# VectorE masks unit 3 of a pair before it copies the scores of unit 4

## Chip, cores and metric
One core of one Trainium2 chip. The metric is the device time of one execution in microseconds (us). The kernel before was timed three times; every time below is from these runs or from one further, profiled execution.

## What is computed
Three parts follow each other. Attention over 4 batches of 8 heads (576 tokens, 64 channels a head), with scores more than tau below the row's maximum left out:

```python
scores = scale * np.matmul(q, k.transpose(0, 1, 3, 2))
thresh = np.max(scores, axis=-1, keepdims=True) - tau
scores = np.where(scores >= thresh, scores, -1000000000.0)
scores = scores - np.max(scores, axis=-1, keepdims=True)
attn = np.exp(scores)
attn = attn / (np.sum(attn, axis=-1, keepdims=True) + 1e-09)
return np.matmul(attn, v).astype(np.float32)
```

Its output, as x of 4 x 576 x 512, goes through a block that mixes tokens (576 to 256 to 576) and channels (512 to 1536 to 512), and then through one with an input projection to 1024 channels, a convolution over three tokens, a sigmoid gate and an output projection. All is in fp32; the large products are made of three products of rounded parts.

## The kernel before
**Pairs, units, steps.** The 32 heads are worked in 16 pairs (k = 0 to 15). A pair has five units: units 0 to 3 are 128 query rows of both heads each, and unit 4, the mixed one, holds the last 64 rows of both heads in one tile of 128. So units 0 to 3 have two halves (one for each head), and unit 4 has one. A unit takes this way:
- TensorE computes its scores into PSUM (`scores`; L999 for units 0 to 3, eight matmuls; L1004 for unit 4, four matmuls).
- VectorE copies each half to SBUF as `negs`, scaled and negated, and gets the row's extreme in the same instruction (`copy_out`, L841, 128x576).
- ScalarE takes the exponentials (`exp_unit`, L591, one for each half) and then the thresholds (L594).
- VectorE multiplies the exponentials by the comparison with the threshold and sums the row (`mask`, L858, one for each half).
- TensorE transposes the result (`turn_probs`, L1025 for units 0 to 3, L1034 for unit 4; the keys' tails by `turn_tails`, L1079), ScalarE drains it (L608 and others), and TensorE multiplies with v.

**Order.** The order on each engine is written out by hand. A pair's body has five steps, s = 0 to 4. In step s TensorE issues the scores of unit s + 2, ScalarE its exponentials, VectorE its copy and then the masks of unit s + 1, and TensorE turns unit s. Units past 4 belong to the next pair. The third step is s = 2: there VectorE copies unit 4 and masks unit 3. Pairs 0 to 3 and 14 to 15 are written out; pairs 4 to 13 run in a hardware loop of two pairs an iteration.

**Beside it.** The previous pair's output is turned, normalised (`normalise`, L881, on VectorE in step 3; L662 on ScalarE in step 2), split into rounded parts on GpSimd (L440, L471), and mixed over tokens: a hidden part in odd pairs from 3 on (L1146) and an output part in even pairs from 4 on (L1175). GpSimd also splits weights (L447, L454, L483) in the early pairs and adds partial results (L498).

**What waits for what around the change.**
- `scores` of unit 0 of the next pair waits until VectorE has copied all halves up to unit 4, since it overwrites all four score banks.
- `exp_unit` of unit 4 waits for the copy of unit 4.
- `copy_out` of a unit waits for the masks of the unit two before it, whose `negs` slot it takes.
- `mask` of unit 3 waits for the exponentials and thresholds of unit 3, and for the turned tails of unit 1 (L1079 of step 1), after which its `prob` slot is free. ScalarE's first drain of step 2 (`drain_out`, L641) waits for the same transpose.
- `turn_probs` of unit 3 waits for the masks of unit 3.

After the 16 pairs come the channel mixing (L1203, L1218) and the last block (L1318, L1303).

Of the kernel before, what the change touches and what calls it, by code (L numbers as in the profile page):

```python
# [25 lines left out]
def build(nc, qk_in, v_in, tau, w_tok1, w_tok2, w_ch1, w_ch2, w_in, conv_w, w_out, out):  # L26
# [168 lines left out]
    with ctx:  # L195
# [118 lines left out]
        def tiles_to(g, t):  # L314

            return TILES * g + min(2 * t, TILES)

        def slot_of(k, t):

            return (NT * k + t) % 2  # L320
# [501 lines left out]
        def _(dve):  # L822
# [9 lines left out]
            def copy_out(unit):  # L832

                g, k, t = unit
                i = slot_of(k, t)
                if NT * k + t >= 2:
                    before = (g, t - 1) if t >= 1 else (g - 1, FULL)
                    dve.wait_ge(mask_done, tiles_to(*before))
                dve.wait_ge(s_done, NT * g + t + 1)
                for h in range(2 if t < FULL else 1):  # L840
                    nc.vector.tensor_scalar(negs[:, i, h, :].rearrange("p (c s) -> p c s", c=2), raw_of[h], neg_scale[:, 0:1], None, ALU.mult, ALU.min,  # L841
                                            accum_out=neg_max[:, i, h:h + 1]).then_inc(max_done, 1)

            def mask(unit):

                g, k, t = unit
                i = slot_of(k, t)
                if NT * k + t >= 2:
                    if t == 1:
                        dve.wait_ge(t_done, NT * g)  # L850
                    else:
                        dve.wait_ge(tail_turned, FULL * g + max(t - 1, 0))
                if t == 0 and k >= 1:
                    dve.wait_ge(sum_done, g)
                dve.wait_ge(thr_done, NT * g + t + 1)
                for h in range(2 if t < FULL else 1):
                    dve.wait_ge(exp_done, tiles_to(g, t) + h + 1)
                    nc.vector.scalar_tensor_tensor(out=prob[:, i, h * S:(h + 1) * S], in0=negs[:, i, h, :],  # L858
                                                   scalar=thresh[:, i, h:h + 1], in1=exps[i][:, h, :],
                                                   op0=ALU.is_le, op1=ALU.mult,  # L860
                                                   accum_out=rowsum[:, 2 * t + h:2 * t + h + 1]).then_inc(mask_done, 1)

            def add_to_sums(at):

                dve.wait_ge(mask_done, TILES * (at.g + 1))
                nc.vector.tensor_scalar(rowsum_pos[:, :], rowsum[:, :], 1e-9, None, ALU.add).then_inc(sum_done, 1)

            def invert_sums(at):

                dve.wait_ge(sum_done, at.g + 1)  # L870
                nc.vector.reciprocal(rinv[at.par][:, :], rowsum_pos[:, :]).then_inc(inv_done, 1)

            def normalise(pair, k):

                dve.wait_ge(xa_done, pair + 1)
                dve.wait_ge(inv_done, pair + 1)
                if k >= 1:
                    dve.wait_ge(x_split, pair)
                    dve.wait_ge(xt_done, pair)
                halves = 2 * FULL  # L880
                nc.vector.tensor_tensor(x32[:, 0:FULL, :].rearrange("p t (h c) -> p (t h) c", h=2),  # L881
                                        out_t[:, :].rearrange("p (n c) -> p n c", c=D),
                                        rinv[k % 2][:, 0:halves].unsqueeze(2).broadcast_to([P, halves, D]), ALU.mult) \
                    .then_inc(x_done, 1)

            def split_first_u():
                dve.wait_ge(pv_done, PAIRS)
                for i in range(2):
                    k = slice(i * KM // 2, (i + 1) * KM // 2)
                    dve.wait_ge(u_hi_first, i + 1)  # L890
                    nc.vector.tensor_tensor(ul[0][:, k, :], uy[:, 0, k, 0:CHUNK], uh[0][:, k, :].bitcast(F32), ALU.subtract) \
                        .then_inc(u_lo_first, 1)
# [6 lines left out]
            def body(at):  # L899
                for s in range(NT):  # L900
                    two, one = at.unit(s + 2), at.unit(s + 1)
                    if two:
                        copy_out(two)
                    if s == 4 and at.units:
                        invert_sums(at)
                    if one:
                        mask(one)
                    if s == 1 and at.k == PAIRS:
                        split_first_u()
                    if s == 3 and at.pv:  # L910
                        normalise(at.g - 1, at.k - 1)
                    if s == 3 and at.units:
                        add_to_sums(at)

            bodies(dve, body)


# [455 lines left out]
```

## Time and profile before

| | us |
|---|---|
| three runs | 848.22, 849.97, 850.17 |
| median | 849.97 |
| profiled execution, its own time | 850.66 |
| its span, first to last instruction | 848.9 |
| busy TensorE | 824.3 (97% of the span) |
| busy VectorE | 422.5 (50%) |
| busy ScalarE | 412.5 (49%) |
| busy GpSimd | 265.7 (31%) |

Busy times are over the whole span. The 16 pairs take the first 320 us or so; there VectorE and ScalarE are busy for some 70 to 80% of each slice of the profile, and after it far less. A busy TensorE is not one at its peak, since its matmuls overlap in the records. The mean granted clock of TensorE was 0.997 of full speed.

### The profile page before, as it was taken

What the parts mean: (1) busy time and instruction counts of PE and PEld (TensorE: products, weight loads), DVE (VectorE), ACT (ScalarE), POOL (GpSimd) and SP (SyncE); (2) the same over time, 40 slices, a digit from 0 to 9 for tenths busy, and PEclk for the clock granted to TensorE, in tenths of its full rate; (3) what the DMA queues carried; (4) which work ended last, traced back from release to release, by engine and by line L of the source; (5) the groups of instructions that cost most, each with busy time, mean ns of one, the idle gap of its engine ahead of it and who ended that gap; (6) DMA issues with size and microseconds to landing.
All of it is one profiled execution on the core that took longest, in us unless ns stands there. A gap on an engine that the chain in (4) does not pass through costs nothing.

```text
span 848.9 us, 15131 instructions
## 1 busy us (share of the span) xinstructions
PE 824.3 (97%) x5656; PEld 669.5 (79%) x5656; DVE 422.5 (50%) x829; ACT 412.5 (49%) x914; POOL 265.7 (31%) x202
## 2 busy tenths in 40 slices
PE   8999999999999998899999999999999999999998
PEld 4666776767777766788888888888899989898996
DVE  6897878787877774501211211211214819156380
ACT  4887887877878785211211201211114737355461
POOL 0062415142332323470200100120291726428170
PEclk9999999999999999999999999999999999999999
DMA  9311111111111114000000000000320010100101
GB/s 266 111 48 47 48 48 46 46 46 46 46 46 46 50 16 149 1 1 0 1 1 1 0 1 1 1 0 1 128 71 2 1 51 1 45 17 0 49 0 62
DMA packets 20906, 32.70 MB, mean 39 GB/s; under 512 B 4416, under 2 KB 11136, under 8 KB 20864
## 3 DMA queue, kind: packets, MB, share of 16 engines
q1 hardware_dynamic: 20864, 32.13, 11.7%
q8 instruction: 28, 0.46, 0.2%
q14 instruction: 14, 0.11, 0.0%
HBM read 27.41 MB, written 4.72 MB: 38 GB/s over the span
## 4 chain that ended last, share of the span: by engine, by line
PE 84%; DVE 6%; ACT 6%; issue 3%; POOL 0%; ACTq 0%; DVEq 0%; POOLq 0%
PE score L1203 17%; PE score L1318 12%; PE score L999 5%; PE out_t L1218 4%; PE turn_y L1218 4%; PE mixed L1218 4%; PE turn_x L1218 4%; DVE prob L858 4%; PE out_t L1303 4%; PE out_t L1094 4%; PE mixed L1146 3%; PE mixed L1094 3%; PE turn_y L1303 3%; PE mixed L1303 3%; PE turn_x L1303 3%
## 5 line engine op out<-in xcount | busy, mean ns | idle before, releaser
L921 DVE SCALAR_TENSOR_TENSOR h<-score,h 128x512 fp32r<-128x512 f32 (+1 forms) x60 | 38.3, 638 | 243.5 <-ACT h L693 243.5
L693 ACT ACTIVATE h<-score 128x512 fp32r<-128x512 f32 (+1 forms) x60 | 33.3, 555 | 250.5 <-PE score L1203 250.5
L841 DVE TENSOR_SCALAR_CACHE_REDUCE negs<-score,neg_scale 128x576 f32<-128x576 f32 x144 | 112.7, 816 | 58.7 <-PE score L999 34.0
L858 DVE SCALAR_TENSOR_TENSOR prob<-negs,thresh,exps 128x576 f32<-128x576 f32 x144 | 134.2, 964 | 0.3 <-ACT thresh L594 0.3
L591 ACT ACTIVATE exps<-negs,neg_max 128x576 f32<-128x576 f32 x144 | 104.6, 772 | 1.9 <-DVE negs L841 1.5
L999 PE MATMUL score<-qk 64*128 64x288 f32 x512 | 85.5, 434 | 1.6 <-DVE negs L841 1.0
L1203 PE MATMUL score<-uh,w1h 128*128 128x512 f32 (+1 forms) x240 | 86.9, 368 | 0.0
L1203 PE MATMUL score<-uh,w1l 128*128 128x512 f32 (+1 forms) x240 | 86.8, 368 | 0.0
L1203 PE MATMUL score<-ul,w1h 128*128 128x512 f32 (+1 forms) x240 | 86.8, 368 | 0.0
L559 POOL TENSOR_TENSOR zl<-z,zh 128x512 fp32r<-128x512 f32 x32 | 54.2, 1694 | 98.7 <-ACT zh_t L779 98.7
L999 PEld LDWEIGHTS score<-qk 64*128 64x128 f32 x512 | 46.9, 188 | 28.0 <-issue 13.1
L506 POOL TENSOR_TENSOR ul<-uy,uh 128x256 fp32r<-128x256 f32 (+6 forms) x7 | 16.7, 2402 | 161.7 <-ACT uh L680 161.7
L961 DVE SCALAR_TENSOR_TENSOR conv<-hpad,cw,conv 128x576 f32<-128x576 f32 x32 | 27.2, 850 | 77.4 <-ACT conv L792 77.3
L1025 PEld LDWEIGHTS turn_x<-ident,prob 64*128 64x128 f32 x512 | 41.4, 139 | 22.1 <-issue 16.4
L608 ACT ACTIVATE probT<-turn_x 128x512 f32<-128x512 f32 x64 | 38.2, 596 | 41.0 <-PE turn_y L1025 40.3
L1318 PE MATMUL score<-yl,wih 128*128 128x288 f32 x256 | 54.9, 296 | 0.0
L1318 PE MATMUL score<-yh,wil 128*128 128x288 f32 x256 | 54.8, 296 | 0.0
L1318 PE MATMUL score<-yh,wih 128*128 128x288 f32 x256 | 54.8, 296 | 0.0
L1025 PE MATMUL turn_x<-ident,prob 64*128 64x64 f32 x512 | 46.8, 225 | 6.4 <-DVE prob L858 4.3
L490 POOL TENSOR_TENSOR h1l<-h1f,h1h 128x256 fp32r<-128x256 f32 x16 | 11.7, 728 | 127.7 <-ACT h1f L651 127.7
L1203 PEld LDWEIGHTS score<-uh,w1l 128*128 128x128 f32 x240 | 45.3, 189 | 7.6
L1203 PEld LDWEIGHTS score<-ul,w1h 128*128 128x128 f32 x240 | 45.3, 189 | 7.6
(184 smaller groups left out, 2010.0 us busy)
## 6 DMA issues: line engine op xcount, KB each, us to landing
qk<-in_qk SPq DMA_DIRECT2D x16, 640.0 KB, 3.9
vm<-in_v SPq DMA_DIRECT2D x16, 320.0 KB, 4.2
result<-ostage SPq DMA_DIRECT2D x16, 256.0 KB, 2.1
w1f<-in_moe_w_ch SPq DMA_DIRECT2D x4, 768.0 KB, 10.8
w2f<-in_moe_w_ch SPq DMA_DIRECT2D x4, 768.0 KB, 7.4
wif<-in_moe_w_in SPq DMA_DIRECT2D x1, 2048.0 KB, 7.8
wof<-in_moe_w_out SPq DMA_DIRECT2D x8, 256.0 KB, 2.6
wt2f<-in_moe_w_tok SPq DMA_DIRECT2D x1, 576.0 KB, 9.4
```

The source lines that it names most:

```text
L559: nc.gpsimd.tensor_tensor(zl[:, t, :], z32[:, t % 2, 0:MAIN], zh[:, t, :].bitcast(F32), ALU.subtract)
L591: nc.scalar.activation(exps[i][:, h, :], negs[:, i, h, :], ACT.Exp, bias=neg_max[:, i, h:h + 1], scale=-1.0).then_inc(exp_done, 1)
L841: nc.vector.tensor_scalar(negs[:, i, h, :].rearrange("p (c s) -> p c s", c=2), raw_of[h], neg_scale[:, 0:1], None, ALU.mult, ALU.min, accu ...
L858: nc.vector.scalar_tensor_tensor(out=prob[:, i, h * S:(h + 1) * S], in0=negs[:, i, h, :], scalar=thresh[:, i, h:h + 1], in1=exps[i][:, h, ...
L921: nc.vector.scalar_tensor_tensor(out=h3[:, n % RING, 1, 0:w], in0=hidden_banks[n % 4][:, 0:w], scalar=0.0, in1=h3[:, n % RING, 0, 0:w].bit ...
L999: mm = nc.tensor.matmul(score[:, 2 * h + c, 0:HALF], qT[par][rows, t * P:(t + 1) * P], kT[par][rows, halves[c]])
L1025: mm = nc.tensor.transpose(turn[r][:, to:to + D], prob[rows, i, k_at:k_at + P], ident[rows, rows])
L1094: nc.tensor.matmul(bank[mine, 0:HALF], vm[par][:, kt, mine], probT[par][:, h, kt, c * HALF:(c + 1) * HALF], start=(kt == 0), stop=False, s ...
L1203: mm = nc.tensor.matmul(hidden_banks[n % 4][:, 0:w], wt[:, c, kt, :], x[:, kt, 0:w], start=(i == 0), stop=(i == 3 * KM - 1))
L1218: mm = nc.tensor.matmul(sum_banks[mt][:, 0:w], wt[:, c, o:o + P], h3[:, n % RING, part, 0:w], start=(c == 0 and i == 0), stop=(c == KC - 1 ...
L1303: mm = nc.tensor.matmul(bank, z, wt[:, kt, :], start=(kt == 0 and n == 0), stop=(kt == KF - 1 and n == 2))
L1318: mm = nc.tensor.matmul(in_banks[c % 2][:, i, 0:HALF], wt[:, kt, c * P:(c + 1) * P], y[:, kt, i * HALF:(i + 1) * HALF], start=(n == 0), st ...
```

## The change
In step s = 2 the masks of unit 3 are issued before the copy of unit 4 instead of after it. In every other step the order stays. No instruction is added or taken away, on any engine.

```diff
             def body(at):
                 for s in range(NT):
                     two, one = at.unit(s + 2), at.unit(s + 1)
+                    if one and s == 2:
+                        mask(one)
                     if two:
                         copy_out(two)
                     if s == 4 and at.units:
                         invert_sums(at)
-                    if one:
+                    if one and s != 2:
                         mask(one)
                     if s == 1 and at.k == PAIRS:
                         split_first_u()
```

## Rows read from the trace of the kernel before

**Rows 1.** The page's chain that ended last: shares of the span by engine.
```profile
PE 84%; DVE 6%; ACT 6%; issue 3%; POOL 0%; ACTq 0%; DVEq 0%; POOLq 0%
```

**Rows 2.** The page's costliest groups: the copies and the masks; busy, mean ns | idle before.
```profile
L841 DVE TENSOR_SCALAR_CACHE_REDUCE negs<-score,neg_scale 128x576 f32<-128x576 f32 x144 | 112.7, 816 | 58.7 <-PE score L999 34.0
L858 DVE SCALAR_TENSOR_TENSOR prob<-negs,thresh,exps 128x576 f32<-128x576 f32 x144 | 134.2, 964 | 0.3 <-ACT thresh L594 0.3
```

**Rows 3.** Chain in order of time, pairs 0 to 2: start us, us, what.
```profile
21.25 1.49 DVE prob L858 x4
...
38.59 1.49 DVE prob L858 x4
...
56.80 1.49 DVE prob L858 x4
```

**Rows 4.** Timeline of pair 0, step 2, by engine: start us, us, what.
```profile
20.42 0.82 DVE L841 TENSOR_SCALAR_CACHE_REDUCE negs<-score,neg_scale 128x576 f32<-128x576 f32 x1
...
22.76 0.82 DVE L841 TENSOR_SCALAR_CACHE_REDUCE negs<-score,neg_scale 128x576 f32<-128x576 f32 x1
...
20.25 0.29 ACT L594 ACTIVATE thresh<-neg_max,tau_pos 128x2 f32<-128x2 f32 x1
...
21.39 1.24 PE L999 MATMUL score<-qk 64*128 64x288 f32 x8
```

**Rows 5.** Timeline of pair 1, step 2 (in brackets: idle before, released by).
```profile
36.75 0.41 ACT L641 ACTIVATE oT<-out_t 128x288 f32<-128x288 f32 x1 [0.83 <-PE out_t L1079]
...
37.76 0.82 DVE L841 TENSOR_SCALAR_CACHE_REDUCE negs<-score,neg_scale 128x576 f32<-128x576 f32 x1 [1.78 <-PE score L1004]
```

**Rows 6.** Timeline of pair 2, end of step 1 and step 2, VectorE and GpSimd.
```profile
53.85 1.58 DVE L858 SCALAR_TENSOR_TENSOR prob<-negs,thresh,exps 128x576 f32<-128x576 f32 x1
...
55.98 0.82 DVE L841 TENSOR_SCALAR_CACHE_REDUCE negs<-score,neg_scale 128x576 f32<-128x576 f32 x1 [0.54 <-PE score L1004]
...
54.95 1.60 POOL L483 TENSOR_TENSOR w1l<-w1f,w1h 128x512 fp32r<-128x512 f32 x1
```

**Rows 7.** Timeline of a mask beside a split of GpSimd, first step of a pair.
```profile
209.69 2.09 DVE L858 SCALAR_TENSOR_TENSOR prob<-negs,thresh,exps 128x576 f32<-128x576 f32 x1
...
209.30 1.87 POOL L471 TENSOR_TENSOR xl<-x,xh 128x640 fp32r<-128x640 f32 x1
```

**Rows 8.** Timeline of an even pair of the loop, step 2 and start of step 3.
```profile
215.88 0.41 ACT L641 ACTIVATE oT<-out_t 128x288 f32<-128x288 f32 x1 [0.85 <-PE out_t L1079]
...
216.78 0.82 DVE L841 TENSOR_SCALAR_CACHE_REDUCE negs<-score,neg_scale 128x576 f32<-128x576 f32 x1 [1.30 <-PE score L1004]
...
218.40 0.78 ACT L591 ACTIVATE exps<-negs,neg_max 128x576 f32<-128x576 f32 x1
...
218.48 1.24 PE L999 MATMUL score<-qk 64*128 64x288 f32 x8
...
220.22 0.33 PE L1079 MATMUL mixed<-ident,prob 128*128 128x128 f32 x1
```

**Rows 9.** Timeline of an odd pair of the loop, the same places.
```profile
235.40 0.41 ACT L641 ACTIVATE oT<-out_t 128x288 f32<-128x288 f32 x1 [0.80 <-PE out_t L1079]
...
236.34 0.82 DVE L841 TENSOR_SCALAR_CACHE_REDUCE negs<-score,neg_scale 128x576 f32<-128x576 f32 x1 [1.78 <-PE score L1004]
...
237.25 1.24 PE L999 MATMUL score<-qk 64*128 64x288 f32 x8
...
237.96 0.78 ACT L591 ACTIVATE exps<-negs,neg_max 128x576 f32<-128x576 f32 x1
...
239.49 0.33 PE L1079 MATMUL mixed<-ident,prob 128*128 128x128 f32 x1 [0.23 <-ACT x L662]
...
239.64 0.59 ACT L608 ACTIVATE probT<-turn_x 128x512 f32<-128x512 f32 x1
```

**Rows 10.** Windows in pair 3: busy us of PE, PEld, DVE, ACT, POOL; PEclk; DMA.
```profile
62.80:66.20 3.40, 2.28 (x26) 1.45 (x25) 3.36 (x8) 2.35 (x6) 3.32 (x3) 1.00 0.00 0
66.20:69.60 3.40, 3.40 (x16) 1.71 (x16) 3.40 (x7) 2.59 (x5) 3.08 (x3) 0.50 0.00 0
```

## The prediction
> **What bounds the kernel now.** I read the page's chain first, because the shares of busy time say little here: the change touches only the first part, the 16 pairs. TensorE holds 84% of the chain over the whole span, VectorE and ScalarE 6% each [rows 1]. The page's groups then give the size of what is moved: a mask lasts 0.96 us in the mean, a copy 0.82 us, and VectorE stood idle for 58.7 us before its copies, 34.0 us of it waiting for scores [rows 2]. So over most pairs VectorE has time to spare, and a mask could be slid into such a wait for nothing. Whether that helps or hurts is read where it happens: the chain in order of time, stage by stage, and beside it the timeline of each engine in step 2.
>
> There the pairs fall in two kinds. In pairs 0 to 2 the chain runs through the masks of unit 3 themselves: 1.49 us for the two of them, three times [rows 3]. VectorE issues copy 4, mask 3, mask 3, copy 0 of the next pair, with no hole. While it masks, TensorE makes the scores of the next unit 0 (1.24 us in pair 0 [rows 4]); the masks hide this round trip. From pair 3 on, the chain goes in step 2 through ScalarE and TensorE, and VectorE waits (1.30 us in an even pair, 1.78 us in an odd one) for unit 4's scores before it copies them [rows 8, 9].
>
> **The change, step by step.** It adds no work. The two masks of unit 3 come first and occupy VectorE for 1.48 us from issue to issue (half of 1.49, rounded, for each [rows 3]). The copy of unit 4 comes behind them, so the next scores come later, and nothing lies between that copy and the copy of the next unit 0: VectorE waits for the round trip openly. The slip of the next unit 0 is what I add up.
>
> *Pair 0.* Before, the copy of unit 4 starts at 20.42, ends at 21.24, scores start at 21.39 (0.15 later) and end at 22.63, and the next copy starts at 22.76 (0.13 later) [rows 4]. After: the thresholds of unit 3 end at 20.54 [rows 4]; with some 0.04 us for the wait, an estimate, the masks start at 20.58, the copy at 22.06, it ends at 22.88, the scores run from 23.03 to 24.27, and the next copy starts at 24.40: **+1.64**. Bounds: were the masks free to start at 20.42, +1.48; with 0.1 us more of waiting, +1.74.
>
> *Pair 1.* The masks can't start before the tails of unit 1 are turned, which ScalarE's drain at 36.75 also waited for [rows 5]. So masks at 36.75, copy at 38.23 in place of 37.76 [rows 5]: **+0.47**. The masks fill part of the 1.78 us of idle time; the rest of them pushes the copy. Scores and next copy slip by as much, since the round trip takes 0.15 + 1.24 + 0.13 us as in pair 0. Bounds: 0.4 to 0.6.
>
> *Pair 2.* VectorE is free at about 55.36 (the mask at 53.85 takes 1.58, and the next one issues some 0.07 before its end, as 0.82 us masks do at a pitch of 0.745) [rows 3, 6]. But GpSimd's L483 runs from 54.95 to 56.55 [rows 6]. What that does to a mask is seen elsewhere [rows 7]: a mask from 209.69 to 211.78 beside L471, which ended at 211.17; it took 2.09 instead of 0.82 us and ended 0.61 us after GpSimd. Applied here: the first mask ends at 56.55 + 0.61 = 57.16, the second issues at 57.09, the copy at 57.83 in place of 55.98: **+1.85**. Were there no such block, the copy would start at 55.36 + 1.48 = 56.84, +0.86. These are the bounds, and I take the upper, because the nearest row shows a block of just this kind. Before, the masks of unit 3 came after L483 had ended, and that cover is lost.
>
> The Trainium skill, "SBUF — State Buffer", section "Who interferes with whom", has VectorE and GpSimd share one pair of SBUF ports: a VectorE instruction with two SBUF inputs, as the mask is, contends with GpSimd, and issue order decides who is held up. L483 was issued first, so by that rule the mask is blocked (sum 3.96); if the mask went first, the sum would be about 2.97. It also says that a VectorE instruction with at most one SBUF input, as the copy is, does not contend outside certain modes: this speaks against putting masks rather than the copy there. Rows 7 agree for the mask.
>
> *Even pairs of the loop.* Masks from 215.88, copy from 217.36 to 218.18, in place of 216.78 to 217.60. ScalarE wants it at 218.40, TensorE at 218.48 [rows 8]: 0.22 and 0.30 us are left. Cost 0; what hides the slip is TensorE's L1175 work and ScalarE's drains. If the cover were 0.3 us short, each even pair would pay about that.
>
> *Odd pairs of the loop.* Masks from 235.40, copy from 236.88 to 237.70 in place of 236.34 to 237.16. ScalarE's exponentials want it at 237.96. TensorE's scores, which followed the copy by 0.09 us, go from 237.25 to 237.79: +0.54. From scores to the next L1079 TensorE needs 1.74 us when nothing is waited for (218.48 to 220.22), so it comes at 239.53, against 239.49 before, when it waited for ScalarE; and ScalarE's drain of the turned unit 3 starts at 239.64, held by ScalarE's own queue [rows 8, 9]. So 0.00 to 0.04 us is lost, six pairs (3, 5 to 13), at most 0.2 in all. Pair 14 is like the even ones; pair 15 has no next scores to delay. The next copy, later by 0.2 to 0.3 us, falls in VectorE's idle time [rows 2].
>
> **Sum.** 1.64 + 0.47 + 1.85 = 3.96 us, 4.0 with a trace of the odd pairs. All later work hangs on the chain, so I expect it to arrive at the end whole. The profiled execution took 850.66 us with a span of 848.9, 0.7 us above the median of 849.97; its 4 us put on the median give **854.0**.
>
> **Rivals.**
> - *The clock falls once more* (0.20). Before, after a stretch of 3.40 us in which TensorE was busy for 2.28, the granted clock was 0.50 (1.2 instead of 2.4 GHz) for the next 3.40 us [rows 10]. The change makes TensorE wait 1.6 us more in pair 0 and 1.9 us more in pair 2, in one go each. Half speed for the 3.4 us of that stretch costs up to 1.7 us. One more fall gives 855.7, two 857.4; and the fall there now may shift or go, 852.3. The Trainium skill, "TensorE: Matmul & The Clock Gate", section "What's actually happening", ties the clock to how busy the engine has been recently; by that rule an added wait makes a fall likelier, and the one in rows 10 agrees.
> - *No block by GpSimd in pair 2, or part of a slip absorbed* (0.12): 3.0 us, 853.0.
> - *The slips are absorbed* (0.10): TensorE catches up in pairs 1 to 3, where it has holes for VectorE. Against it: the chain runs through these masks. 850 to 851.
> - *The margins of the loop pairs are too thin* (0.06): 0.22 us to ScalarE and 0.04 to TensorE. If each of 12 pairs pays 0.3 us, 3.6 us more: 857.6.
> - *Faster* (0.04). The masks fill the 1.30 and 1.78 us in which VectorE waits [rows 8, 9]. It decides from the point where VectorE's copy of the next unit 0, or the turning of unit 3, sets the end of a loop pair. Then up to about 1.5 us in each of 13 pairs, 20 us, could be had; if only a fifth is, 4 us less the 4.0 lost early, and all above it is a gain: 840 to 847. Against it: in rows 8 and 9 both engines that follow are held by others.
>
> **Numbers.** The forecast itself, 853.2 to 854.8, has 0.48. The range reaches down to the case without the block or with one fall fewer and up to two falls more: 851.2 to 857.5, leaving out the absorbed and the faster case and most of the thin margins. About 0.3%, 2.5 us, is what a measurement of this kernel can tell from no change. Slower by more: forecast, clock, no block, thin margins, 0.84, less 0.02 for the low end of them, 0.82. Within it: 0.13. Faster: 0.05.
>
> **What would show it.** In the profile after, in pairs 0 to 2: masks of unit 3 at 20.6, then idle time of VectorE of about 1.4 us before each copy of the next unit 0, released by L999; a mask of about 1.8 us in pair 2 beside L483; pair 3 begins 4.0 us later than before. From there on the two traces keep that distance, and a loop of two pairs takes as long as before. The prediction is wrong if the distance shrinks in pairs 1 to 3, if it grows in each loop pair (drain or exponentials of ScalarE then wait for L841), or if the clock's low stretches differ in number.

## The result, and the profile after

The changed kernel took 854.78 us in the median of 6 runs (853.97 to 856.05), the kernel before 849.84 us (848.22 to 850.53): ratio 1.0061, interval 1.0051 to 1.0071. That is slower by 4.3 to 6.0 us, where 854.0 us and a range of 851.2 to 857.5 were forecast.

The page of the changed kernel; its chain by engine first, then the groups of masks and copies, and the two whose waits for the copy L841 grew. Line numbers in the rows of VectorE and ScalarE shown here stay, those of TensorE go up by two; in the kernels of the experiments they go up by one to four.

```profile
PE 84%; DVE 7%; ACT 5%; issue 4%; POOL 0%; DVEq 0%; ACTq 0%; POOLq 0%
...
L858 DVE SCALAR_TENSOR_TENSOR prob<-negs,thresh,exps 128x576 f32<-128x576 f32 x144 | 135.3, 972 | 10.6 <-PE out_t L1081 9.0
L841 DVE TENSOR_SCALAR_CACHE_REDUCE negs<-score,neg_scale 128x576 f32<-128x576 f32 x144 | 112.6, 816 | 50.8 <-PE score L1001 49.9
L591 ACT ACTIVATE exps<-negs,neg_max 128x576 f32<-128x576 f32 x144 | 104.6, 772 | 3.8 <-DVE negs L841 3.4
L1001 PE MATMUL score<-qk 64*128 64x288 f32 x512 | 86.3, 434 | 8.7 <-DVE negs L841 8.5
```

Against [rows 2]: the masks now wait 10.6 us, 9.0 of it for the turned tails; of the copies' idle time 49.9 us is waiting for L1001, against 34.0 for L999. In total VectorE's waits hardly changed (50.8 + 10.6 = 61.4 us, against 58.7 + 0.3 = 59.0). What matters is the last row: TensorE's scores stood idle for 8.7 us, 8.5 of it for VectorE's copy. The group for L999 had 1.6 us there before, 1.0 of it for L841. Of the 8.5 us, 4.3 are the scores behind unit 4 in pairs 0, 1 and 2 (1.82, 0.51 and 1.94 us), and 3.0 are waits of 0.50 us in six odd pairs from 3 on, which cost nothing, as shown below; most of the rest was there before.

The chain in order of time, pairs 0 to 2. The same places as in [rows 3] now have a score row, because nothing covers it:

```profile
21.17 0.82 DVE prob L858 x3
21.99 0.75 DVE negs L841 x2
22.88 1.25 PE score L1001 x8
...
38.17 1.00 DVE prob L858 x3
39.65 0.09 DVE prob L858
39.74 0.75 DVE negs L841 x2
40.62 1.25 PE score L1001 x8
...
59.00 0.82 DVE prob L858 x3
59.81 0.75 DVE negs L841 x2
60.70 1.25 PE score L1001 x8
```

The timeline of the changed kernel, VectorE in pairs 0 and 1, then VectorE and GpSimd in pair 2, answers to [rows 4, 5, 6]:

```profile
20.42 0.82 DVE L858 SCALAR_TENSOR_TENSOR prob<-negs,thresh,exps 128x576 f32<-128x576 f32 x1 [0.25 <-issue]
...
21.91 0.81 DVE L841 TENSOR_SCALAR_CACHE_REDUCE negs<-score,neg_scale 128x576 f32<-128x576 f32 x1
...
24.25 0.82 DVE L841 TENSOR_SCALAR_CACHE_REDUCE negs<-score,neg_scale 128x576 f32<-128x576 f32 x1 [1.52 <-PE score L1001]
...
38.17 0.82 DVE L858 SCALAR_TENSOR_TENSOR prob<-negs,thresh,exps 128x576 f32<-128x576 f32 x1 [0.71 <-PE out_t L1081]
...
39.65 0.82 DVE L841 TENSOR_SCALAR_CACHE_REDUCE negs<-score,neg_scale 128x576 f32<-128x576 f32 x1
...
41.99 0.82 DVE L841 TENSOR_SCALAR_CACHE_REDUCE negs<-score,neg_scale 128x576 f32<-128x576 f32 x1 [1.52 <-PE score L1001]
...
57.25 1.82 DVE L858 SCALAR_TENSOR_TENSOR prob<-negs,thresh,exps 128x576 f32<-128x576 f32 x1
59.00 0.81 DVE L858 SCALAR_TENSOR_TENSOR prob<-negs,thresh,exps 128x576 f32<-128x576 f32 x1
59.74 0.81 DVE L841 TENSOR_SCALAR_CACHE_REDUCE negs<-score,neg_scale 128x576 f32<-128x576 f32 x1
62.07 0.82 DVE L841 TENSOR_SCALAR_CACHE_REDUCE negs<-score,neg_scale 128x576 f32<-128x576 f32 x1 [1.52 <-PE score L1001]
...
56.84 1.60 POOL L483 TENSOR_TENSOR w1l<-w1f,w1h 128x512 fp32r<-128x512 f32 x1
```

Three times VectorE waits 1.52 us between the copy of unit 4 and the next copy. The blocked mask runs 57.25 to 59.07; L483 ended at 58.44, 0.63 us earlier. How far each pair's first copy (unit 0) stands behind the same copy of the kernel before, from the two timelines:

| first copy of pair | before | after | shift |
|---|---|---|---|
| 0 | 8.29 | 8.08 | -0.21 |
| 1 | 22.76 | 24.25 | +1.49 |
| 2 | 40.10 | 41.99 | +1.89 |
| 3 | 58.32 | 62.07 | +3.75 |
| 5 | 99.50 | 102.90 | +3.40 |
| 13 | 259.86 | 263.24 | +3.38 |
| 15 | 300.03 | 303.42 | +3.39 |

Between pairs 0, 1, 2 and 3 the shift grows by 1.70, 0.40 and 1.86 us, 3.96 in all; these are called the steps below. From pair 5 on nothing is added. The spans differ by 852.2 - 848.9 = 3.3 us. Between pair 3 and pair 5 some 0.35 us comes back: both traces have one stretch at half clock in pair 3, but at 66.2 us before and at 69.0 us after, beside other work. (Such a stretch, in which the granted clock is 0.50, is called a low stretch or a fall of the clock below.)

Windows of the changed kernel, columns as in [rows 10]:

```profile
65.60:69.00 3.40, 2.65 (x18) 1.33 (x16) 3.40 (x8) 2.85 (x8) 3.17 (x4) 1.00 0.02 5
69.00:72.40 3.40, 2.92 (x20) 1.85 (x22) 3.36 (x9) 2.19 (x4) 3.32 (x3) 0.50 0.00 0
```

In the second of these windows TensorE is busy for 2.92 us, not for all of it as in [rows 10], so less of its work was slowed.

An odd pair of the loop (VectorE, TensorE, ScalarE), against [rows 9]:

```profile
238.84 0.82 DVE L858 SCALAR_TENSOR_TENSOR prob<-negs,thresh,exps 128x576 f32<-128x576 f32 x1 [0.89 <-PE out_t L1081]
...
240.32 0.82 DVE L841 TENSOR_SCALAR_CACHE_REDUCE negs<-score,neg_scale 128x576 f32<-128x576 f32 x1
...
241.20 1.24 PE L1001 MATMUL score<-qk 64*128 64x288 f32 x8 [0.50 <-DVE negs L841]
...
242.87 0.33 PE L1081 MATMUL mixed<-ident,prob 128*128 128x128 f32 x1
...
243.01 0.59 ACT L608 ACTIVATE probT<-turn_x 128x512 f32<-128x512 f32 x1
```

All comes 3.4 us later here. The copy comes 3.98 us later and the scores 3.95, 0.55 us more than the rest; L1081 is back at 3.38, ScalarE's drain at 3.37. The slip lives for 1.7 us and ends in a wait for ScalarE that was there before.

### The profile page after: what moved, and what is told of

The parts are those of the page before. It is cut to its first block, busy times and chain, and to the rows that moved or that the text cites. A ratio compares the mean times of both kernels' runs of the same rounds, so it can differ in the third digit from the quotient of the medians.

```text
span 852.2 us, 15131 instructions
## 1 busy us (share of the span) xinstructions
PE 822.2 (96%) x5656; PEld 669.1 (79%) x5656; DVE 423.5 (50%) x829; ACT 413.1 (48%) x914; POOL 265.7 (31%) x202
## 4 chain that ended last, share of the span: by engine, by line
PE 84%; DVE 7%; ACT 5%; issue 4%; POOL 0%; DVEq 0%; ACTq 0%; POOLq 0%
PE score L1205 17%; PE score L1320 12%; PE score L1001 6%; PE out_t L1220 4%; PE turn_y L1220 4%; PE mixed L1220 4%; PE turn_x L1220 4%; DVE prob L858 4%; PE out_t L1305 4%; PE out_t L1096 3%; PE mixed L1148 3%; PE mixed L1096 3%; PE turn_y L1305 3%; PE mixed L1305 3%; PE turn_x L1305 3%
## 5 line engine op out<-in xcount | busy, mean ns | idle before, releaser
L858 DVE SCALAR_TENSOR_TENSOR prob<-negs,thresh,exps 128x576 f32<-128x576 f32 x144 | 135.3, 972 | 10.6 <-PE out_t L1081 9.0
L841 DVE TENSOR_SCALAR_CACHE_REDUCE negs<-score,neg_scale 128x576 f32<-128x576 f32 x144 | 112.6, 816 | 50.8 <-PE score L1001 49.9
L1001 PE MATMUL score<-qk 64*128 64x288 f32 x512 | 86.3, 434 | 8.7 <-DVE negs L841 8.5
L1001 PEld LDWEIGHTS score<-qk 64*128 64x128 f32 x512 | 47.5, 188 | 35.9 <-issue 17.5
L1205 PEld LDWEIGHTS score<-uh,w1h 128*128 128x128 f32 x240 | 45.1, 188 | 7.4
```

The lines of the kernel that those rows point to most:

```text
L1001: mm = nc.tensor.matmul(score[:, 2 * h + c, 0:HALF], qT[par][rows, t * P:(t + 1) * P], kT[par][rows, halves[c]])
L1205: mm = nc.tensor.matmul(hidden_banks[n % 4][:, 0:w], wt[:, c, kt, :], x[:, kt, 0:w], start=(i == 0), stop=(i == 3 * KM - 1))
```

## The experiments

Eleven experiments, two of them repeats of the kernel before and of the changed kernel, all beside runs of the kernel before on the same chip. Each run also gives its span and mean clock. One stretch of 3.4 us at half clock in 850 us takes about 0.002 off the mean. The 65 runs of the kernel before on three chips show what goes with it: 26 had 0.999 and a median span of 847.0 us, 29 had 0.997 and 848.3 us (848.1 to 848.6 on the three chips), five 0.995 and 849.8 us. So medians move by a microsecond with the luck of the clock, and below spans are compared at the same clock where the question is finer than that. Shifts are those of the first copies, as in the table above, counted from the first copy of pair 0.

**Which pairs: `early_pairs` and `late_pairs`.**

```diff
+                    early = s == 2 and at.k < 3      # late_pairs: at.k >= 3
+                    if one and early:
+                        mask(one)
                     if two:
                         copy_out(two)
...
-                    if one:
+                    if one and not early:
                         mask(one)
```

> The new order in pairs 0, 1 and 2 alone. Theory (all of the cost is made in pairs 0 to 2, 1.64 + 0.47 + 1.85 us): span 852.2 to 852.4 with one low stretch of the clock, as the changed kernel; 4 to 5 us over the kernel before in the median. Rival (each loop pair pays a little and the early ones less): clearly less than the changed kernel, 1 to 3 us over.

> The new order in pairs 3 to 15 alone. Theory: no difference from the kernel before that can be measured, within 0.3 us of span, since ScalarE and TensorE want the copy 0.2 to 0.3 us after its new end. Rival (thin margins): 1 to 3.6 us more. Rival (the masks fill idle time of VectorE): less than before.

`early_pairs`: 855.68 us, ratio 1.0075 (1.0062 to 1.0088). Its steps in the trace are 1.69, 0.40 and 1.84 us. The span and the 4 to 5 us that I gave were too low: the median is 6.5 us over that of the kernel before, and spans go from 852.9 us at a clock of 0.996 to 855.1 in the profiled execution. That one has three low stretches, at 61.6, 71.9 and 324.5 us; against the kernel before, with its one stretch in pair 3, the first two add 1.4 us to the shift between pairs 3 and 5, and from pair 5 to pair 15 the shift of the first copies stays within 0.1 us. `late_pairs`: 849.92 us, ratio 1.0001 (0.9992 to 1.0010); 848.3 us at 0.997 and 847.0 at 0.999, as the kernel before on this chip (848.1 and 847.0). All of the cost is made in pairs 0 to 2. In the other 13 the masks do fill idle time of VectorE, as this odd pair of `late_pairs` shows (VectorE), and that buys nothing:

```profile
235.26 0.82 DVE L858 SCALAR_TENSOR_TENSOR prob<-negs,thresh,exps 128x576 f32<-128x576 f32 x1 [0.89 <-PE out_t L1082]
236.01 0.81 DVE L858 SCALAR_TENSOR_TENSOR prob<-negs,thresh,exps 128x576 f32<-128x576 f32 x1
236.75 0.82 DVE L841 TENSOR_SCALAR_CACHE_REDUCE negs<-score,neg_scale 128x576 f32<-128x576 f32 x1
238.92 0.82 DVE L841 TENSOR_SCALAR_CACHE_REDUCE negs<-score,neg_scale 128x576 f32<-128x576 f32 x1 [1.34 <-PE score L1002]
```

The wait of 1.78 us before the copy [rows 9] became 0.89 us before the masks and 1.34 us before the next copy.

**Pair 0 alone: `pair0`** (`early = s == 2 and at.k == 0`, else as above).

> The new order in pair 0 alone, one look. Theory: masks start when the thresholds are there, VectorE then idles for 1.5 us between the copy of unit 4 and the next copy, which comes 1.64 to 1.7 us later measured from the first copy; all of it is still there in pair 3. Rival (a slip is absorbed in pairs 1 to 3): under 1 us is left in pair 3, after a low stretch of the clock is allowed for.

One run, 851.7 us, span 849.9. The copy of unit 4 comes 1.69 us later. The next copy comes 2.63 us later, since a low stretch began at 22.8 us and the scores ran in it; its windows, the one before the fall and the one after:

```profile
19.40:22.80 3.40, 1.26 (x19) 0.90 (x21) 2.88 (x8) 2.33 (x7) 0.00 (x0) 1.00 1.24 299
22.80:26.20 3.40, 3.40 (x26) 2.66 (x26) 1.21 (x3) 1.39 (x4) 0.00 (x0) 0.50 0.66 229
```

So the slip of 1.69 is there, and the fall costs 0.94 us more. At the first copy of pair 3 all of it is left (2.61 us). After pair 3 it is 1.5, because the low stretch that the profiled kernel before had there is missing, and that one was worth 1.1 us: `same_again`, without it, gains 1.11 us on that kernel in pair 3.

**Pair 2 alone, with and without GpSimd beside it: `pair2`, `pool_before`, `pool_pair2`.** `pair2` has the new order for at.k == 2 only. `pool_before` is the kernel before with GpSimd's first weight split moved behind its other splits of pair 2, and `pool_pair2` has both edits.

```diff
                 if k == 2:
                     for kt in range(KT):
                         split_weight(wt2h[:, kt, :], wt2l[:, kt, :], wt2f[:, kt, :], wt_split)
-                if k % 2 == 1 and k < 2 * W1_EARLY:
+                    split_w1(0, True)
+                if k % 2 == 1 and 1 < k < 2 * W1_EARLY:
                     split_w1(g // 2, k == 1)
```

> The new order in pair 2 alone. Theory (the first mask waits for GpSimd's split L483 to end): the mask takes 1.8 us, the copy of unit 4 and all later work come 1.85 us later. Rival (no block): a mask of 0.82 us and 0.86 us.

> The kernel before, with GpSimd's split of the first weight chunk (L447, L483 at 53.3 to 56.6 us) moved one pair later, behind its other splits of pair 2; same work. Theory: the mask before step 2 of pair 2 takes 0.8 instead of 1.6 us, but the copy of unit 4 there still waits for TensorE's scores, so the copy comes at the same time and the end is as before, within 0.3 us. Rival (the mask was on the path): 0.5 us or more less.

> As the run beside it, with the new order in pair 2 alone. Theory (block by GpSimd makes 1.4 us of pair 2's 1.86 us; without it the masks start when the tails are turned, as in pair 1): masks of 0.82 us each and the copy 0.47 us later than in the run beside it. Rival (the mask is slow there for another reason): 1.8 us for the first mask and 1.86 us.

`pair2`: 852.26 us, ratio 1.0029 (1.0020 to 1.0038), shift 1.86 us. `pool_before`: 849.83 us, ratio 1.0005 (0.9995 to 1.0015), and its copy of unit 4 in pair 2 stands where it was (shift -0.01). `pool_pair2`: 849.44 us, ratio 1.0004 (0.9995 to 1.0014); at a clock of 0.999 its median span is 847.6 us, against 847.05 for `pool_before`, in whose trace the mask before step 2 of pair 2 takes 0.81 us in place of 1.58 (expected: 0.8). VectorE in pair 2, first of `pair2`, then of `pool_pair2`:

```profile
54.68 1.81 DVE L858 SCALAR_TENSOR_TENSOR prob<-negs,thresh,exps 128x576 f32<-128x576 f32 x1
56.42 0.81 DVE L858 SCALAR_TENSOR_TENSOR prob<-negs,thresh,exps 128x576 f32<-128x576 f32 x1
57.16 0.80 DVE L841 TENSOR_SCALAR_CACHE_REDUCE negs<-score,neg_scale 128x576 f32<-128x576 f32 x1
```

```profile
54.53 0.82 DVE L859 SCALAR_TENSOR_TENSOR prob<-negs,thresh,exps 128x576 f32<-128x576 f32 x1 [0.26 <-PE out_t L1083]
55.27 0.82 DVE L859 SCALAR_TENSOR_TENSOR prob<-negs,thresh,exps 128x576 f32<-128x576 f32 x1
56.01 0.81 DVE L842 TENSOR_SCALAR_CACHE_REDUCE negs<-score,neg_scale 128x576 f32<-128x576 f32 x1
```

Without the split beside it, the first mask takes 0.82 us and pair 2 costs 0.41 us against `pool_before` (expected: 0.47), as pair 1 does. The same edit of VectorE's order costs 1.9 or 0.4 us, by what GpSimd does at that time.

**One mask ahead: `one_mask`.** The edit is given against the kernel before, shortened: `mask` takes the halves as a second argument, and the masks at their old place are left out in step 2.

```diff
+                    if one and s == 2:
+                        mask(one, (0,))      # first half only
                     if two:
                         copy_out(two)
+                    if one and s == 2:
+                        mask(one, (1,))
```

> Only the first mask of unit 3 goes ahead of the copy of unit 4, the second stays behind it, in all pairs. Theory (the copy slips by what the masks ahead of it don't find in idle time, and the round trip to the next copy is 2.34 us in any case): pair 0 +0.9 us, pair 1 0, pair 2 +1.1 us (the one mask still meets GpSimd's split), loop pairs 0; 2.0 us in all, and fewer low stretches than the changed kernel. Rival (what counts is that nothing covers the round trip behind the copy, so one mask there halves every term): 0.8 + 0.2 + 0.9.

852.35 us, ratio 1.0023 (1.0014 to 1.0032). The steps are 0.96, 0.00 and 1.10 us: the theory's, not half of each. Low clocks are fewer too, as expected (table below). VectorE in pair 0:

```profile
20.17 0.82 DVE L858 SCALAR_TENSOR_TENSOR prob<-negs,thresh,exps 128x576 f32<-128x576 f32 x1 [0.26 <-issue]
20.91 0.81 DVE L841 TENSOR_SCALAR_CACHE_REDUCE negs<-score,neg_scale 128x576 f32<-128x576 f32 x1
21.65 0.81 DVE L858 SCALAR_TENSOR_TENSOR prob<-negs,thresh,exps 128x576 f32<-128x576 f32 x1
23.25 0.82 DVE L841 TENSOR_SCALAR_CACHE_REDUCE negs<-score,neg_scale 128x576 f32<-128x576 f32 x1 [0.78 <-PE score L1003]
```

From the copy of unit 4 to the next copy it is 2.34 us with one mask between, 2.34 with none (21.91 to 24.25 above) and 2.34 with two (20.42 to 22.76 [rows 4]). The round trip through TensorE sets it; what costs is whatever puts the copy off.

**The clock: `same_again`, `after_again`, `filled`, `filled6`.** The first two are the kernel before and the changed kernel again. The others give TensorE something to do in the two long waits that the change makes; results of these matmuls are used by nothing.

```diff
                 for s in range(NT):
                     two = at.unit(s + 2)
+                    if s == 3 and k in (0, 2):
+                        pe.wait_ge(max_done, tiles_to(g, FULL))
+                        for _ in range(6):           # filled: 13
+                            nc.tensor.matmul(score[:, 2, 0:P], ident[:, :], ident[:, :])
                     if two:
                         scores(two)
```

> The kernel before, unchanged, run as the others are, to see the span and the mean granted clock of each execution. If the clock's low stretches come by chance in this kernel too, some executions show 0.997 or 0.999 and spans of 846.5 to 849; the changed kernel showed 0.997, 0.995 and 0.993 with spans of 852.2, 853.0 and up to 854.2. Theory: never under 0.995 here. Rival (the clock has nothing to do with the change): the same mix of clocks as in the changed kernel.

> The changed kernel, unchanged, beside the others on one chip. Theory: about 4.0 us over the kernel before at the same number of low stretches (847.0 at a clock of 0.999, so 851.0 there), and more low stretches than before: most executions at 0.993 to 0.997, spans of 852 to 854.5. Rival (clock mix as before): spans of 851.0 to 852.5 in all.

> The changed kernel, with 13 further 128x128 matmuls of TensorE in pairs 0 and 2 ahead of the scores of the next unit 0, into a score bank that is free and is overwritten by those scores; their results are used by nothing. They take about 1.4 us of the waits of 1.83 and 1.95 us. Theory (the added waits make the clock fall more often): mean clock 0.997 or above in every execution, spans of 852.2 to 852.5, median about 0.8 us under that of the changed kernel. Rival (the falls have other causes): clocks of 0.995 and 0.993 as before and the same median, 4.9 us over the kernel before.

> The changed kernel with 6 matmuls in place of 13 in each of the two waits: each is two passes of 0.12 us in the trace of the run with 13, so 6 take 1.4 us and end before the scores may start (13 took 3.07 us and pushed them by about 1.0 us). Theory (the added waits bring further low stretches of the clock): mean clock 0.997 to 1.0, spans of 850.9 to 852.5, median 1 us or more under the changed kernel on the same chip. Rival (falls are independent of the waits): the same clocks and the same median as the changed kernel.

| kernel | runs | mean of the clocks | lowest | runs under 0.997 | median us |
|---|---|---|---|---|---|
| before, three chips | 65 | 0.998 | 0.995 | 5 | 848.89 to 850.25 |
| same_again | 12 | 0.998 | 0.995 | 1 | 849.71 |
| late_pairs | 11 | 0.998 | 0.997 | 0 | 849.92 |
| pool_pair2 | 11 | 0.999 | 0.997 | 0 | 849.44 |
| pool_before | 11 | 0.998 | 0.995 | 1 | 849.83 |
| one_mask | 11 | 0.997 | 0.995 | 2 | 852.35 |
| pair2 | 11 | 0.996 | 0.995 | 5 | 852.26 |
| changed kernel | 6 | 0.995 | 0.993 | 4 | 854.78 |
| after_again | 5 | 0.996 | 0.993 | 4 | 854.90 |
| early_pairs | 5 | 0.993 | 0.991 | 5 | 855.68 |
| filled | 5 | 0.998 | 0.997 | 0 | 855.74 |
| filled6 | 5 | 0.998 | 0.997 | 0 | 854.11 |

So low clocks are rare without a long added wait of TensorE, come in about half of the runs with the one of pair 2, and in most runs with both.

`after_again` has a ratio of 1.0051 (1.0037 to 1.0064), `filled6` 1.0040 (1.0026 to 1.0054) and `filled` 1.0076 (1.0063 to 1.0089). In `filled` my 13 matmuls were 26 passes and took 3.07 us, TensorE's scores came too late by 1.0 us in pair 0, and its median says nothing about the clock; its clocks do. In `filled6` TensorE, in pair 0, ended the fill in time and still waited for VectorE:

```profile
20.45 1.50 PE L1234 MATMUL score<-ident 128*128 128x128 f32 x12
22.44 1.24 PE L1001 MATMUL score<-qk 64*128 64x288 f32 x8 [0.48 <-DVE negs L841]
```

Its steps are 1.70, 0.41 and 1.85 us, so the change itself costs the same 3.96 us, and its clocks are those of the kernel before. Its median is 0.8 us below that of the changed kernel on the same chip, where I expected 1 us or more; that fits a low stretch less, though the two intervals overlap. In `same_again` the kernel before never fell under 0.995, as expected; that value came up once, with a span of 850.2 us, above the 846.5 to 849 that I gave.

The traces show where the falls are, which the means can't. In `after_again` one begins at 23.15 us, behind the added wait of pair 0, as in `pair0`; in `early_pairs` one begins at 61.6 us, behind the added wait of pair 2. The windows before and after each fall, first of `after_again`, then of `early_pairs`:

```profile
19.75:23.15 3.40, 1.35 (x15) 1.10 (x17) 2.38 (x8) 2.33 (x7) 0.00 (x0) 1.00 1.19 292
23.15:26.55 3.40, 3.40 (x26) 2.68 (x24) 2.17 (x5) 1.86 (x6) 0.00 (x0) 0.50 0.69 235
...
58.20:61.60 3.40, 1.48 (x16) 1.14 (x17) 2.04 (x6) 2.27 (x6) 0.00 (x0) 1.00 0.85 285
61.60:65.00 3.40, 3.40 (x28) 2.67 (x26) 2.99 (x8) 3.04 (x7) 0.15 (x1) 0.50 0.01 4
```

Such a wait does not always bring a fall: in the profiled changed kernel TensorE was busy for 1.19 of the 3.40 us before 22.8 us, and the clock stayed at 1.00. And not every fall stands behind an added wait. `after_again`, `early_pairs`, `pair2`, `one_mask` and `filled6` each have one that begins between 320.1 and 324.5 us, where the 16 pairs end, and `filled` has one at 28.9 us. Against `same_again`, whose trace has no low stretch among the pairs or there, the fall at the end of the pairs costs 1.3 to 1.6 us (the difference of the spans, less the shift at pair 15). Why falls come there in these traces and not in the others is open.

## Why the prediction was right, point by point

- **Pair 0, +1.64:** 1.70. The masks began 0.08 us after the thresholds' end (20.34 to 20.42), where I had estimated 0.04, and that is most of the difference; the two masks also took 1.49 us from issue to issue (20.42 to 21.91), not 1.48. `one_mask` and `pair0` give the mechanism alone: the copy is put off, the round trip of 2.34 us stays.
- **Pair 1, +0.47:** 0.40. The masks began when the tails were turned, as said, but 0.06 us before ScalarE's drain (38.17 against 38.23), whose start I had taken for theirs.
- **Pair 2, +1.85:** 1.86. The upper bound was the right one. That the three terms add up to 3.96 us in the forecast and in the traces alike is partly luck: they were off by 0.06, -0.07 and 0.01 us. `pool_pair2` shows the block by its absence. By the Trainium skill, "SBUF — State Buffer", section "Who interferes with whom", the mask with its two SBUF inputs is held up by the GpSimd instruction that was issued first, and the copy is not; the traces agree, with 1.82 us for the mask and 0.81 to 0.82 us for every copy of the kernels before and after. One of them, at 55.98 us [rows 6], ran beside L483.
- **Loop pairs, 0:** shown by `late_pairs`. The margins of 0.22 to 0.30 us held. The next copy after an odd pair comes 0.3 us later, as forecast, in idle time.
- **Slips arrive whole:** shown as far as pair 15 for the first copies, less 0.35 us for the other place of the low stretch. `filled6` and `same_again`, whose traces have no low stretch among the pairs, show it without that: counted from the first copy of pair 0, 3.94 us at pair 5 and 3.82 at pair 15.
- **854.0 against 854.78:** measured from median to median the change costs 4.9 us, where 4.0 were forecast; the step that fell short is the one that left the clock as it was. I gave one more fall a chance of 0.20 and up to 1.7 us. That was too low a chance: the profiled execution had no fall more and took 854.02 us, but four of the six runs had a clock of 0.995 or 0.993 with spans of 852.9 to 854.2 us. That the low stretches differ in number was one of my own signs that the prediction is wrong, and in these runs it came true. The price was about right or too high, by the place: 0.94 us behind the wait of pair 0 in `pair0`, 0.74 in `after_again` (at pair 3 its shift against `same_again` is 4.70 us, less the 3.96), 1.3 to 1.6 at the end of the pairs. That the new waits bring falls is supported, not proved, by `filled` and `filled6`, 10 runs without a clock under 0.997, against 11 of the changed kernel with 8 under it, and by `pair2` with 5 of 11 against none of 11 for `pool_pair2`.
- **At an equal clock** of 0.997 the profiled pair differs by 3.3 us, but 848.9 us is the longest span of the kernel before at that clock. The three runs of the changed kernel at 0.997 all have 852.2 us, against 848.3 in the median of the 29, which is 3.9 us (3.6 to 4.1 by the chip that one compares with). So the sum of 3.96 stands in the spans as well as in the traces, and what is left of the 4.9 us goes with the lower clocks.
- **The chances:** those of forecast, clock, no block and thin margins add up to 0.86, not to the 0.84 given. Nothing here hangs on it.

What stays open: what decides whether one of the two waits of 1.8 and 1.95 us brings a fall in a given run, what brings the one at the end of the pairs, and why `early_pairs` had lower clocks than the changed kernel in its five runs, which were on another chip than those of `after_again`. No version here beats the kernel before: the new order has nothing to give in any pair, and `pool_before` is the same within its interval.

## What to carry to other kernels

On an in-order engine, ask of each instruction whose answer another engine needs how long that round trip is and what stands behind it as cover; work moved from behind it to in front of it delays the answer by all that it does not find in idle time there. It is paid once: the 2.34 us from the copy to the next copy stay as they were, and only the wait in them comes into the open. Filling an engine's idle time gains only where that engine's progress sets the end: here 13 pairs gave nothing, and three, where the masks did not fit into the idle time before the copy or into the slack behind it, set the cost in the traces. And look at what the neighbour engine does at the new place, since one mask was priced at 0.8 or 1.8 us by that alone.

## What the runs showed that I had not expected

- The span of one and the same kernel moves by a microsecond with the clock: 847.0 us at 0.999, 848.3 at 0.997 (medians of 26 and 29 runs of the kernel before).
- A wait of TensorE of 1.8 us, added once in 850 us of work, can cost about half as much again through the clock: 1.69 us of slip and 0.94 us of slower scores in the one execution of `pair0`. Some 1.5 us of matmuls that compute nothing, put into each wait, brought the clocks back to those of the kernel before.
- What a fall costs depends on where it comes: 1.1 us in pair 3 of the kernel before, 0.35 us less than that in the changed kernel, where TensorE was busy for 2.92 us of the low stretch, and 1.3 to 1.6 us at the end of the pairs. That it is the work of TensorE on the path at that time that sets it is my reading.
